# Batch 1's attention beside batch 0's mix and output, and the late weights' splits on GpSimd

### Which function is being tuned?

```python
# attention: q softmax over the 64 columns of a head, k softmax over the 576 tokens
q_s = softmax(q, axis=-1)              # exp(q - max) / (sum + 1e-9)
k_s = softmax(k, axis=2)
kv = np.einsum('bhsd,bhse->bhde', k_s, v)
x = np.einsum('bhsd,bhde->bhse', q_s, kv)      # then heads side by side: [B, S, 512]
# mix
h = gelu_tanh(x @ w_in)                        # 1024 columns
u, v = h[..., :512], h[..., 512:]
v_n = (v - mean) / np.sqrt(var + 1e-06) * g_ln
v_s = np.einsum('ts,bsd->btd', w_sg, v_n) + b_sg[None, :, None]
x = x + (u * v_s) @ w_out
# convolution
h = np.maximum(x @ w_in2, 0.0)
conv_out = conv_w[0] * h[t-1] + conv_w[1] * h[t] + conv_w[2] * h[t+1]
out = (h * sigmoid(conv_out)) @ w_out2
```

### Which lines change?

In `body(0, 1, 2)`, TensorE does no attention of batch 1 between the u units; q of batch 1 is turned, and its k and v multiplied, after the second, third and fourth spatial unit. ScalarE does batch 1's exponentials of q and k after the four u gelus, and in that body the first u gelu goes ahead of the first split of normalised v. VectorE does the maxima of q and k of batch 1 behind the splits of x, its q sums between the affine steps, and the maxima of batch 2 around the last additions. The low halves of the spatial and output weights and batch 1's k subtraction go from VectorE to GpSimd. SyncE loads q of batch 1 before its k and v, right behind the first spatial weights, and the output weights last, to the place where kT of batch 1 lay. In `body(1, 2, 3)` TensorE turns the first tile of q after the v part, and part of batch 2's exponentials are done there. The number of matmuls is the same. Bodies 2 to 7 and the convolution are as before.

```diff
@@ -217,10 +217,10 @@
                   wout[0][:, f:f + 2, :], wout[1][:, f:f + 2, :], plain(at, 2, D))
-                 for f, at in ((0, UT_AT), (2, UT_AT + 1024))]
+                 for f, at in ((0, KT_AT), (2, KT_AT + 1024))]
         W_SG = [(w_sgT[j * P:(j + n) * P, :].rearrange("(a p) n -> p a n", p=P),
                  wsg[0][:, j:j + n, :], wsg[1][:, j:j + n, :], plain(at, n, T))
-                for j, n, at in ((0, 2, X1_AT), (2, 2, VG_AT + 3 * F), (4, 1, BSG_AT))]
+                for j, n, at in ((0, 2, X1_AT), (2, 2, UT_AT), (4, 1, BSG_AT))]
@@ -300,6 +300,8 @@
                     e.wait_ge(k_neg, negs(b - 1))
+                if isinstance(b, int) and b == 2:
+                    e.wait_ge(w_out_lo, len(W_OUT))
                 e.dma_start(k_view, kT[b].rearrange("(p a) s -> p a s", a=DT)).then_inc(kT_in, 16)
@@ -336,45 +338,53 @@
                 load_w(W_IN[d], w_in_raw[d])
+            load_w(W_SG[2], w_sg_raw[2])
+            e.wait_ge(kv_step, NJ - 1)
+            load_w(W_SG[0], w_sg_raw[0])
+            load_q(1)
+            e.wait_ge(w_lo, 2)
+            load_w(W_SG[1], w_sg_raw[1])
             load_kT(1)
-            load_w(W_SG[2], w_sg_raw[2])
+            load_k(1)
             e.dma_start(gcol, g_ln).then_inc(consts_in, 16)
             e.dma_start(conv, conv_w).then_inc(consts_in, 16)
+            e.wait_ge(w_sg_lo[2], 1)
+            e.dma_start(bsg, b_sg.partition_broadcast(P)).then_inc(consts_in, 16)
             load_v(1, 0)
             load_v(1, 1)
-            load_k(1)
             load_v(1, NJ - 1)
-            load_w(W_SG[0], w_sg_raw[0])
-            e.wait_ge(w_lo, 1)
-            load_w(W_OUT[0], w_out_raw[0])
-            load_q(1)
             spread_kmax(1)
+            for n in range(len(W_OUT)):
+                load_w(W_OUT[n], w_out_raw[n])
...
-            e.wait_ge(w_lo, DT)
-            load_w(W_OUT[1], w_out_raw[1])
-            load_w(W_SG[1], w_sg_raw[1])
-            e.wait_ge(w_sg_lo[2], 1)
-            e.dma_start(bsg, b_sg.partition_broadcast(P)).then_inc(consts_in, 16)
-
             def body(m, n):
+                if isinstance(m, int) and m == 0:
+                    move_tail(m)
+                    load_v(m + 1, 2)
+                    load_v(m + 1, 3)
+                    load_kT(n)
+                else:
+                    if n is not None:
+                        load_kT(n)
+                    load_v(m + 1, 2)
+                    move_tail(m)
+                    load_v(m + 1, 3)
                 if n is not None:
-                    load_kT(n)
-                load_v(m + 1, 2)
-                move_tail(m)
-                load_v(m + 1, 3)
-                if n is not None:
-                    spread_kmax(n)
+                    if not (isinstance(m, int) and m == 0):
+                        spread_kmax(n)
                     load_v(n, 0)
...
                     load_v(n, NJ - 1)
+                    if isinstance(m, int) and m == 0:
+                        spread_kmax(n)
@@ -650,8 +660,9 @@
                         x_piece(m, d + 2)
-                late = isinstance(m, int) and m == 0
-                if a is not None and not late:
+                start = isinstance(m, int) and m == 0
+                late = isinstance(m, int) and m == 1
+                if a is not None and not start and not late:
                     turn_q(a, 0)
@@ -661,11 +672,21 @@
                     u_unit(m, f)
-                    if f % 2 == 0:
+                    if f % 2 == 0 and not start:
                         kv_and_turn(f // 2)
...
                     sg_unit(m, f)
-                    if f < 2:
+                    if start:
+                        if f == 1:
+                            turn_q(a, 0)
+                            kv_and_turn(0)
+                        elif f == 2:
+                            kv_and_turn(1)
+                            kv_and_turn(2)
+                        elif f == 3:
+                            kv_and_turn(3)
+                            kv_piece(a, NJ - 1)
+                    elif f < 2:
                         kv_and_turn(2 + f)
@@ -815,8 +836,6 @@
                     e.wait_ge(w_lo, DT)
-                elif u == 1:
-                    e.wait_ge(w_sg_lo[1], 1)
                 if u == 2:
@@ -839,7 +858,7 @@
                 elif f == 0:
-                    e.wait_ge(w_out_lo, len(W_OUT))
+                    e.wait_ge(w_sg_lo[1], 1)
                 e.activation(uT[:, f, :].rearrange("p (a b) -> p a b", a=2), main_sets[f % 2][:, :, 0:NH],
@@ -923,46 +942,49 @@
                 hi_x(0, 0)
+                hi_late(W_SG, w_sg_raw, w_sg_hi[2], 2)
                 hi_x(0, 1)
                 hi_late(W_SG, w_sg_raw, w_sg_hi[0], 0)
-                hi_late(W_SG, w_sg_raw, w_sg_hi[2], 2)
...
                 start = isinstance(m, int) and m == 0
+                late = isinstance(m, int) and m == 1
...
                 hi_x(m, DT - 2)
+                if late:
+                    exp_k(a, 2)
+                    exp_q(a, 2)
+                hi_x(m, DT - 1)
                 if start:
-                    for u in range(NU):
-                        exp_q(a, u)
-                hi_x(m, DT - 1)
+                    hi_late(W_SG, w_sg_raw, w_sg_hi[1], 1)
                 hi_x_tail(m)
...
                         hi_w2(w)
-                if start:
-                    hi_late(W_SG, w_sg_raw, w_sg_hi[1], 1)
-                    hi_late(W_OUT, w_out_raw, w_out_hi, 0)
-                    hi_late(W_OUT, w_out_raw, w_out_hi, 1)
-                    for u in range(NU):
-                        exp_k(a, u)
                 gelu_v(m, 0)
...
                 copy_tail(m)
-                tile(0)
+                if not start:
+                    tile(0)
                 gelu_v(m, 2)
-                hi_vn(m, 0)
+                if not start:
+                    hi_vn(m, 0)
                 for f in range(FT):
                     gelu_u(m, f)
-                    if f % 2 == 0:
+                    if start and f == 0:
+                        hi_vn(m, 0)
+                    if f % 2 == 0 and not start:
                         tile(f // 2 + 1)
+                    if start and f >= 2:
+                        hi_late(W_OUT, w_out_raw, w_out_hi, f - 2)
                     if f == (0 if a is not None else 1):
@@ -971,8 +993,22 @@
                     hi_w2(4)
+                if start:
+                    for u in range(NU):
+                        exp_q(a, u)
+                    for u in range(NU):
+                        exp_k(a, u)
                 for f in range(FT):
-                    if f < 2:
+                    if start:
+                        if f == 1:
+                            tile(0)
+                            tile(1)
+                        elif f == 2:
+                            tile(2)
+                        elif f == 3:
+                            tile(3)
+                            tile(4)
+                    elif f < 2:
                         tile(3 + f)
...
@@ -989,12 +1025,20 @@
                         hi_x(a, d - 2)
-                        if n is not None:
+                        if start:
+                            if d == 2:
+                                exp_q(n, 0)
+                                exp_q(n, 1)
+                            else:
+                                exp_k(n, 0)
+                        elif n is not None:
                             exp_k(n, d - 2)
...
                     store_x1(m, d)
-                if n is not None:
+                if start:
+                    exp_k(n, 1)
+                elif n is not None:
                     exp_k(n, 2)
...
@@ -1313,64 +1340,79 @@
                 lo_q(0, 4)
-                max_k(1, 0)
                 lo_x(0, 0)
                 lo_x(0, 1)
-                max_k(1, 1)
-                lo_w_sg(0)
-                lo_w_sg(2)
-                max_q(1, 0)
-                max_q(1, 1)
-                max_q(1, 2)
...
                 start = isinstance(m, int) and m == 0
+                late = isinstance(m, int) and m == 1
...
-                if a is not None and not start:
+                if a is not None and not start and not late:
                     sum_q(a, 0)
...
                 if start:
+                    max_q(a, 0)
+                elif late:
                     sum_q(a, 0)
-                if a is not None:
+                elif a is not None:
                     sum_q(a, 1)
                 lo_x(m, DT - 1)
-                if a is not None:
+                if start:
+                    max_q(a, 1)
+                    max_q(a, 2)
+                    max_k(a, 0)
+                    max_k(a, 1)
+                elif late:
+                    sum_q(a, 1)
+                    sum_q(a, 2)
+                elif a is not None:
                     sum_q(a, 2)
...
                         lo_w2(w)
-                if start:
-                    for u in range(NU):
```

(83 more changed lines are left out.)

### What does the profiler show before the change?

How to read it: one execution, slowest core, us unless ns; L and a number is a source line. 1 busy time by engine, 2 the same in 40 slices (tenths; PEclk the granted TensorE clock), 3 DMA queues, 4 the chain that set the end, 5 groups by cost and what they waited for, 6 DMA issues and landing times.

```text
span 949.7 us, 14686 instructions
## 1 busy us (share of the span) xinstructions
PE 925.5 (97%) x5980; PEld 865.6 (91%) x5980; DVE 607.9 (64%) x951; ACT 375.8 (40%) x564; POOL 345.7 (36%) x222
## 2 busy tenths in 40 slices
PE   6689999999999999999999998999999999999998
PEld 6589999899999998999999997999999989999987
DVE  6784765657747656576356797866667676667660
ACT  3561543434524434345224245533434343434331
POOL 4742634446436344464304233322232222232220
PEclk8889999999999999999999999999999999999999
DMA  9805216125062161340312302020202020200001
GB/s 316 272 20 166 91 30 189 50 75 193 12 164 92 32 190 46 80 138 12 132 53 95 110 13 73 12 77 24 78 23 73 23 72 23 82 25 18 29 23 55
DMA packets 50482, 77.84 MB, mean 82 GB/s; under 512 B 4336, under 2 KB 22768, under 8 KB 49520
## 3 DMA queue, kind: packets, MB, share of 16 engines
q1 hardware_dynamic: 45808, 67.48, 22.3%
q10 hardware_dynamic: 4608, 9.44, 2.6%
HBM read 56.97 MB, written 18.89 MB: 80 GB/s over the span
## 4 chain that ended last, share of the span: by engine, by line
PE 90%; DVE 5%; DMA 1%; issue 1%; ACT 1%; POOL 0%; SPq 0%; ACTq 0%; DVEq 0%
PE psum L437 54%; PE psum L429 28%; PE psum L495 4%; PE psum L578 2%; PE psum L471 2%; PE psum L530 1%; DMA plain_arena<-in_q 1%; DVE plain_arena L1291 1%; DVE split_arena L1273 1%; DVE split_arena L1409 0%; DVE plain_arena L1289 0%; PE psum L450 0%; DMA plain_arena<-in_k 0%; DVE plain_arena L1094 0%; DVE plain_arena L1105 0%
## 5 line engine op out<-in xcount | busy, mean ns | idle before, releaser
L437 PE MATMUL psum<-split_arena 128*128 128x288 f32 x4032 | 560.8, 297 | 6.2 <-ACT plain_arena L823 2.7
L437 PEld LDWEIGHTS psum<-split_arena 128*128 128x128 f32 x4032 | 547.3, 189 | 13.0 <-ACT plain_arena L823 3.1
L429 PE MATMUL psum<-split_arena 128*128 128x512 f32 x1248 | 299.1, 394 | 4.6 <-DVE split_arena L1409 2.6
L429 PEld LDWEIGHTS psum<-split_arena 128*128 128x128 f32 x1248 | 232.3, 189 | 52.1 <-DVE split_arena L1409 3.5
L1535 POOL TENSOR_TENSOR plain_arena<-plain_arena 128x576 f32<-128x576 f32 x64 | 107.8, 1684 | 281.2 <-ACT plain_arena L891 281.2
L1294 DVE SCALAR_TENSOR_TENSOR plain_arena<-plain_arena 128x576 f32<-128x576 f32 x64 | 96.2, 1503 | 2.2
L1289 DVE TENSOR_SCALAR plain_arena<-plain_arena 128x576 f32<-128x576 f32 x64 | 36.0, 563 | 90.6 <-ACT plain_arena L885 90.6
L1492 POOL TENSOR_TENSOR plain_arena<-plain_arena 128x576 f32<-128x576 f32 x32 | 46.6, 1455 | 123.3 <-DVE plain_arena L1218 123.3
L885 ACT ACTIVATE plain_arena<-psum 128x576 f32<-128x576 f32 x64 | 41.7, 651 | 105.7 <-PE psum L437 74.6
L891 ACT ACTIVATE plain_arena<-plain_arena 128x576 f32<-128x576 f32 x64 | 43.7, 682 | 42.9 <-DVE split_arena L1409 39.8
L1218 DVE SCALAR_TENSOR_TENSOR plain_arena<-psum,plain_arena 128x576 f32<-128x576 f32 x32 | 26.2, 818 | 53.7 <-PE psum L578 53.7
(11 more groups left out here) (81 smaller groups left out, 756.9 us busy)
## 6 DMA issues: line engine op xcount, KB each, us to landing
x_dram<-plain_arena ACTq DMA_DIRECT2D x32, 288.0 KB, 2.1
plain_arena<-x_dram SPq DMA_DIRECT2D x8, 1152.0 KB, 5.5
out_rows<-plain_arena SPq DMA_DIRECT2D x36, 256.0 KB, 2.0
plain_arena<-in_v SPq DMA_DIRECT2D x32, 256.0 KB, 3.2
plain_arena<-in_kT SPq DMA_DIRECT2D x7, 1152.0 KB, 9.2
plain_arena<-in_k SPq DMA_DIRECT2D x7, 1024.0 KB, 5.4
plain_arena<-in_q SPq DMA_DIRECT2D x7, 1024.0 KB, 5.7
plain_arena<-in_w_in SPq DMA_DIRECT2D x8, 512.0 KB, 5.6
```

The costliest lines, as they stand in the source:

```text
L429: mm = e.matmul(out, stat[s], mov[m], start=first and n == 0, stop=last and n == 2, skip_group_check=True)
L437: mm = e.matmul(out[:, h, 0:NH], stat[s], mov[m][:, h * NH:(h + 1) * NH], start=first and n == 0, stop=last and n == 2, skip_group_check=True)
```

### What were the times without the change?

| | |
|---|---|
| time, median of three | 952.97 us |
| profiled execution: its time, its span | 951.53 us, 949.7 us |
| TensorE matmul busy | 925.5 us (97%), 5980 instructions |
| VectorE busy | 607.9 us (64%) |
| ScalarE busy | 375.8 us (40%) |
| GpSimd busy | 345.7 us (36%) |
| chain of waits that ended last | TensorE 90%, VectorE 5%, DMA 1%, ScalarE 1% |
| mean granted TensorE clock | 0.989 |

### What was expected?

TensorE, busy 97% of the span, was taken to set the time, with gains only in the first sixty-odd microseconds: 952.97 - 8.8 (6.66 waits, 2.1 clock) + 2 gave about 946 us, range 942.0 to 951.5 with 8 chances in 10.

### Faster or slower?

New time over old: 0.9976, so close to no change.

The changed kernel takes 949.84 us (median of 20 runs, 948.10 to 952.12), beside 952.34 us for the kernel before in the same series: a ratio of 0.9976, with a 95% interval of 0.9967 to 0.9984. It is faster, by 2.5 us.

The account below looks back on a forecast made before the run.

Parts of the forecast that it names:

- The three waits: In batch 0's mix, TensorE's waits of 2.08, 1.91 and 2.67 us for batch 1's work would go, saving 6.66 us.
- The clock: Around those pauses the granted clock of 0.73 and 0.84 would stay full, saving 2.1 us.
- The spatial product in time: First spatial unit's last part, 13.3 + 3.3 us after the first u unit, gets v's tail just in time.
- 2 us off for one short wait: Cost allowed for one new wait behind the spatial product's start, at batch 1's q chain: 2 us.
- way to a slower kernel: q's scaling on GpSimd over 6 us late, batch 2's loads delaying TensorE 5 us more: about 956 us; slower: 0.07.
- middle case: The forecast time itself, 946.0 us, with one short new wait of 2 us.
- nothing over: Batch 1's q exponential, sum and scale on three engines just fit beside two spatial units, about 8 us, without slack.

### Why was the prediction wrong?

The forecast was 946.0 us, 942.0 to 951.5, and, with 8 chances in 10, a gain of over 0.3%; measured are 949.84 us and 0.9976, a gain of 0.24%. The direction was right, but the gain was 2.5 us and not 7, so the size was wrong.

**The three waits.** The forecast took off 6.66 us, since TensorE's waits for batch 1's late maxima, exponentials and sums would go. They went. With the clock, the forecast lead was 8.8 us, and the trace shows the first u unit 9.9 us earlier (46.98 against 56.88 us), 9.3 us without the tile of q that was only moved. Right, with some luck: the clock of 30 to 36 us, which varies from run to run, was 0.76 in this trace and 0.65 in that of the kernel before, an estimated 0.7 us (6.00 x 0.11) of the lead.

**The clock.** The forecast gave 2.1 us for stretches at 0.73 and 0.84, expecting full clock without the pauses. In 36 to 66 us the changed kernel has 1.00 throughout. Right there, but behind the new wait of 2.64 us the clock fell to 0.87 and 0.84.

**The spatial product in time.** The forecast said that the last part of the first spatial unit would just have v's tail, 13.3 + 3.3 us after the first u unit. It started 17.1 us after it, 0.9 us of which was a wait for a u gelu, and did not wait for the tail, whose move was issued 13.8 us after the first u unit. Right.

**The new waits, "2 us off for one short wait".** This is the step that failed: a term of 2 us that measured 3.4 + 4.2 = 7.6 us between the landmarks of the two traces. So 9.3 - 7.6 = 1.7 us of the lead was left in the traces, and 2.5 us by the medians. The term had two parts. The forecast's way to a slower kernel, 956 us, named both places, but its middle case had neither at its price.

The first is the scaling of batch 1's q on GpSimd. The forecast had that chain at "nothing over" and took it for one short wait. TensorE waited 2.64 us there, and 0.87 us before it for a u gelu that stood behind the split of normalised v. The cause was GpSimd's order: it had the gate ahead of the scaling, and the gate had to wait for VectorE. With the one scaling moved ahead of the gate the wait was 0.63 us and the kernel 0.9952 of the time before, 2.3 us less than the changed kernel.

The second, and larger, is the seam from batch 0's output to the v part of batch 1. The forecast named batch 2's late start only as the way to a slower kernel, and blamed VectorE's additions; its middle case gave the seam nothing. The trace shows four waits of TensorE there, 0.85 + 0.74 + 0.51 + 0.92 = 3.0 us, and 4.2 us lost in all. The other 1.2 us lie in the same steps as the waits and are not resolved further.

**The main cause.** The gain was given back because work that the change had moved stood, on engines that work in order, ahead of work that TensorE needed. Batch 1's attention now ends right before the output, so batch 2's preparation falls into the seam, and the change put its exponentials on ScalarE ahead of the splits of batch 1's x, where ScalarE stood waiting for GpSimd (2.26 and 1.29 us in the changed kernel) while TensorE needed those splits. With the scaling moved and nothing but the place of these exponentials changed, the waits ahead of the third and fourth x (1.72 and 0.89 us) went to zero, the seam fell from 33.3 to 30.3 us, and the ratio from 0.9952 to 0.9922. The two changes of order together gave 945.97 us, 7.0 us less than the kernel before beside it: the size of gain that was forecast for the changed kernel. In the traces 6.8 us of a lead of 9.8 us (the tile of q taken off) were then left at batch 1's v tail. So the gain was real, and most of what was given back went to the order of instructions on GpSimd and ScalarE. What the exponentials' place cost was measured only with the scaling moved; alone, on the changed kernel, it was not run.

What did not set the seam alone: the q maxima on VectorE (three reductions cut from 1.21, 1.21 and 0.67 us to 0.21, 0.21 and 0.17 left the ratio at 0.9969, since VectorE waited 2.00 us for a store instead), and the one slow store (with batch 3's kT held back the wait behind it went, the next wait grew from 0.51 to 1.71 us, and the ratio was 0.9972). Each stood beside other waits of the same stretch, and removing one showed the next.

The stores of batch 0's x, for which VectorE waits, are part of what is left, and their share is not measured apart. The Trainium skill, "DMA: Bandwidth & Descriptors", section "Issuing engines are not separate DMA queues", says that transfers started by different engines run on the same 16 DMA engines and interleave. The traces agree: stores issued by ScalarE that landed in a median of 2.1 us in the kernel before took up to 5.9 us in the changed kernel beside a load of 1152 KB issued by SyncE, and 3.8 us at most when that load was held back. That load is not the only suspect: with the scaling moved, the store that VectorE waited for took 4.4 us and had all but landed when that load was issued, behind a stretch in which batch 2's loads kept the DMA engines' share at 0.98 (84 to 90 us). With the exponentials moved as well it took 4.6 us, and VectorE waited 1.36 us for it. How much of the last 2.9 us of the seam (30.3 against 27.4) this makes stays open.

### What carries over to other kernels?

When work is moved out of the way of one stage, follow it to the place where it lands, and follow its successor too: here the moved attention of batch 1 pushed batch 2's preparation into the next seam. For each engine read the instruction that stands ahead of the one the critical engine needs, and ask what that one waits for; a gate ahead of a scaling, or an exponential ahead of a split, cost 2.3 and 2.9 us in a kernel that gained 2.5 us in all. Measure between landmarks on the bottleneck engine (lead at A, lead at B), not only at the end: one of several waits taken away alone showed nothing in the time.

### What did the runs show of the hardware?

The same wait did not always bring the clock down. Behind TensorE's waits of 2.64 us in the changed kernel and 2.65 us with batch 3's kT load held back the granted clock was 0.87 and 0.84, and 0.93 and 0.79; behind the wait of 2.68 us with batch 2's q maxima cut to 4 of 64 columns it was 1.00 in both windows, and that kernel was 1.3 us quicker over the stretch. The kernel with q's scaling ahead of the gate and batch 2's exponentials behind the splits met the same at the change to the convolution, where it waits 1.97 us as the changed kernel does:

```profile
...
570.00:575.00 5.00, 4.07 (x17) 3.75 (x18) 5.00 (x7) 2.84 (x5) 1.76 (x1) 0.73 0.00 0
575.00:580.00 5.00, 5.00 (x28) 4.51 (x28) 1.11 (x2) 0.59 (x1) 0.00 (x0) 0.93 0.74 239
...
```

There the changed kernel kept 1.00, and the other's lead over it fell from 5.1 us to 3.8 us (948.1 - 944.3) in the end. At the start likewise: the clock between 30 and 36 us was 0.62 to 0.87 in kernels that are the same up to there, and the first u unit came between 46.29 and 47.76 us. So differences under about 1.5 us between two single traces say nothing by themselves.

VectorE's subtraction for the low half of the gated u (L1262) took 0.75 and 0.76 us while GpSimd was idle, and 2.30 and 2.18 us beside GpSimd's scalings and splits:

```profile
...
71.19 2.30 DVE L1262 TENSOR_TENSOR split_arena<-plain_arena,split_arena 128x576 fp32r<-128x576 f32 x1
...
78.88 2.18 DVE L1262 TENSOR_TENSOR split_arena<-plain_arena,split_arena 128x576 fp32r<-128x576 f32 x1 [3.10 <-ACT split_arena L869]
...
89.32 0.76 DVE L1262 TENSOR_TENSOR split_arena<-plain_arena,split_arena 128x576 fp32r<-128x576 f32 x1 [0.24 <-ACT split_arena L869]
...
```

The Trainium skill, "GPSIMD Engine Reference", section "8. Key points", says that GpSimd shares its SBUF interfaces with VectorE, with contention for VectorE instructions that have two SBUF inputs. These rows of the changed kernel agree: the subtraction of 2.18 us ran beside a split of the output weights that the change had put on GpSimd, so moving splits there did not free VectorE of their whole cost.
